# An attention and two feed-forward layers in one kernel: the first batch's pooled keys and queries summed on GpSimd

## The chip, the core and the metric

The kernel runs on one core of a Trainium2 chip. A core has five engines that run side by side: TensorE (PE, the matrix multiplier; PEld is its weight load), VectorE (DVE), ScalarE (ACT), GpSimd (POOL) and SyncE (SP, which here only issues DMAs). They meet at semaphores. The metric is the device time of one execution in microseconds (us).

## The reference

```python
B, H, S, D = 4, 8, 576, 64; factor = 4; Sd = 144; scale = 1/8
# q, k, v: (4, 8, 576, 64) float32
q_d, k_d, v_d = (a.reshape(B, H, Sd, 4, D).mean(axis=3) for a in (q, k, v))   # pooled by fours
out_up = repeat(softmax(scale * q_d @ k_d.T) @ v_d, 4, axis=2)
scores = where(|i - j| < 4, scale * q @ k.T, -1e9)                            # a band of 7 keys
attn   = out_up + softmax(scores) @ v
x = attn.transpose(0, 2, 1, 3).reshape(2304, 512)
h = x @ w_in;    x = (h - tanh(h)) @ w_out        # 512 -> 2048 -> 512
h = x @ w2_in;   x = (h * cos(h)) @ w2_out        # 512 -> 2048 -> 512
```

## The kernel before

The four engine programs are written by hand, each in its own order, and meet at semaphores. (`after(n)` is a semaphore's value once n things are done; every such semaphore starts at a credit of 4.)

**Attention** is cut into 36 units, nine for each batch: five local ones (116 queries, two halves of 58 with 64 keys each) and four pooled ones (72 pooled queries, four heads). A unit goes through `scores` (PE), `top_score` and `maximum` (DVE), `exponentials` (ACT), `guard`, `invert`, `normalise` (DVE), `transposes` (PE), `evacuate` (ACT), `mixes` (PE) and `gather` (DVE, into the tile `x`). The first batch's units come in this order: local blocks 0, 1, 2, 3 (units 0 to 3), four pooled ones (units 4 to 7), local block 4 (unit 8, the ninth; `FIRST = 8`). Units 0 to 8 run as a pipeline by themselves: step k of it does the scores of unit k+1, the mixes of k-2 and the transposes of k-1. The 27 units after them are threaded between the matmuls of the first feed-forward layer.

**The pooled sums.** The pooled tiles `qd`, `kd`, `vd` hold sums of four. For every batch the first of the four parts is loaded by a plain DMA from SP (`load_first_of_four`), and the other three are added by three accumulating DMAs each that GpSimd issues (`add_of_four`), one behind the other, since each reads and writes the same tile. The pooled scores wait for all three of both (`q_summed`, `k_summed`).

**The feed-forward layers** take tiles of 384 tokens and 16 steps s for each tile: `hidden(s)` (12 matmuls) and `contract(s)` (12 matmuls). Every float32 operand is split into a high part and a remainder (`hi`, `lo`), three matmuls for a product. `split_x(t, kc)` makes `xh` on ACT and `xl` on DVE from `x`; the weights' `hi` and `lo` are made on GpSimd (`split_wi`, `split_wo`, 512 columns each piece), except for the first four pieces of `w_in`: their `hi` on ACT (`hi_piece`), two `lo` on GpSimd and two on DVE (`lo_piece`). `hidden(0)` needs all of the first token tile's `xl` (`xl_done`), so the `gather` of unit 7, the last that adds to those tokens. `keep_warm` issues matmuls on zeros whose results nobody reads.

Each engine works strictly in its written order. Around the change this is, on PE: `hidden(0)`, the transposes of unit 8, `hidden(1)`, the mixes of unit 8, the scores of unit 9, `hidden(2)`, `contract(0)`, `hidden(3)`, the transposes of unit 9, `contract(1)`, the mixes of unit 9.

Of the kernel before, what the change touches and what calls it, by code (L numbers as in the profile page):

```python
# [37 lines left out]
MASKS = sorted(set(s for pair in SHIFTS for s in pair))  # L38

# [62 lines left out]
def build(nc, qx, kx, vx, qf, kf, v4, w_in, w_out, w2_in, w2_out, const, out):  # L102
    with ExitStack() as ctx:
        sem = lambda name: ctx.enter_context(nc.semaphore(name))
        KB = 1024
        slab = ctx.enter_context(nc.sbuf_tensor("slab", [P, 803 * 64], F32))
# [34 lines left out]
        vd = at("vd", 196.75, [P, 2, DM], F32)  # L141
        pr_first = [at(f"pr{i}", 57 + 2.25 * i, [P, 576], F32) for i in range(3)]
# [10 lines left out]
        q_first, k_first, v_first = sem("q_first"), sem("k_first"), sem("v_first")  # L153
# [81 lines left out]
        def _(sp):  # L235
# [51 lines left out]
            load_first_of_four(0)  # L287
            load_qk(1)
            load_v(0)
# [66 lines left out]
        def _(pe):  # L356
# [8 lines left out]
            def scores(u):  # L365
# [46 lines left out]
            def mixes(u):  # L412
# [14 lines left out]
                else:  # L427
                    pe.wait_ge(v_summed, 48 * (b + 1))
# [7 lines left out]
            def hidden(s):  # L436
                m, t, c = s // STEPS, s // FC, s % FC

                if s < 2:
                    pe.wait_ge(gathered, after(7))  # L440
                elif s < STEPS:
                    pe.wait_ge(g_done, after(s - 2 + 1))
                elif s < STEPS + 2:
                    pe.wait_ge(gathered, after(NU))
                else:
                    pe.wait_ge(g_done, after(s - 4 + 1))
                n, last = 0, 3 * KC - 1
                for kc in range(KC):
                    if c == 0:
                        pe.wait_ge(xl_done, after(KC * t + kc + 1))  # L450
                    if s == 0 and kc >= 2:
                        pe.wait_ge(lo_dve, after(kc - 1))
                    elif s == 0:
                        pe.wait_ge(wi_split, after(kc + 1))
                    elif t % TILES == 0 and c % 4 == 0:
                        pe.wait_ge(wi_split, after(16 * m + c + kc + 1 - 2))
# [4 lines left out]
                mm.then_inc(h_done, 1)  # L461

            def contract(s):
                m, t, c = s // STEPS, s // FC, s % FC
                first, last = c == 0, c == FC - 1
                if t % TILES == 0 and c % 4 == 0:
                    pe.wait_ge(wo_split, after(16 * m + c + 4))
# [3 lines left out]
                if m == 0:  # L471
                    for j in range(KC):
                        if first and t == 0 and j == 0:

                            pe.wait_ge(gathered, after(FIRST + 1))
# [5 lines left out]
                        for n, (w, gg) in enumerate(((hi, g_hi), (lo, g_hi), (hi, g_lo))):  # L481
                            if j == 0 and n == 2:
# [25 lines left out]
            FILL = {0: 7, 1: 2, 2: 8, 3: 3, 5: 2, 6: 2, 7: 2}  # L508
            for k in range(-1, FIRST + 2):
                if k + 1 <= FIRST:  # L510
# [38 lines left out]
        def _(sc):  # L549
# [70 lines left out]
            def hi_piece(c):  # L620
                sc.wait_ge(wi_ld[0][0], 16 * KC)
                nc.scalar.activation(wi_hi_of(0, c), wi_raw[:, c, :], ACT.Copy).then_inc(hi_act, 1)

            for k in range(FIRST + 2):
# [4 lines left out]
                if k in (6, 7):  # L629
                    hi_piece(2 * k - 12)  # L630
# [352 lines left out]
```

## Time and profile before

| | us |
|---|---|
| median of 3 runs | 938.15 |
| lowest, highest | 937.42, 938.30 |
| the profiled execution | 939.05 |
| its span in the trace | 937.3 |
| TensorE busy | 912.2 (97%) |
| VectorE busy | 540.8 (58%) |
| ScalarE busy | 379.6 (40%) |
| GpSimd busy | 161.3 (17%) |

The span runs from the first recorded instruction to the last; the rest of the profiled execution's time lies around it. Starts in the trace are counted from the span's start. A busy share is an average over the whole span; where the engines wait is read from stretches and from the chain that ended last.

### The profile page before, as it was taken

The numbers are of one execution on the slowest core, as the hardware profiler recorded it, in microseconds if no ns is written. First come the engines' busy times: TensorE is split into PE (matmuls) and PEld (weight loads), VectorE is DVE, ScalarE is ACT, GpSimd is POOL, SyncE is SP. The second block draws the span as 40 slices with busy tenths as digits, with TensorE's granted clock in tenths as the row PEclk, the third lists the DMA queues.
The fourth block names the chain that finished last, engine by engine and source line by source line (L and its number), as shares of the span: only waits on it lengthen the run. The fifth ranks groups of instructions, "written<-read, shape, count | busy, mean of one in ns | idle before, by whom it ended". The sixth has DMA issues, their size and how long they took to land.

```text
span 937.3 us, 15833 instructions
## 1 busy us (share of the span) xinstructions
PE 912.2 (97%) x6266; PEld 845.4 (90%) x6266; DVE 540.8 (58%) x1076; ACT 379.6 (40%) x1043; POOL 161.3 (17%) x162
## 2 busy tenths in 40 slices
PE   7579999999999999999999999999999999999998
PEld 5469999999999999999999999998999989999897
DVE  3485554344444434433235598677677777777765
ACT  4444444344334444333223254353443443444443
POOL 2199900020000200000039960000000000000000
PEclk9789999999999999999999999999999999999999
DMA  9956201382101650020034231000001000000000
GB/s 261 303 199 148 65 1 58 96 169 57 47 1 49 149 126 1 24 80 31 4 123 136 90 113 35 32 3 34 34 1 34 34 1 1 34 1 1 35 1 34
DMA packets 30409, 61.99 MB, mean 66 GB/s; under 512 B 2944, under 2 KB 6144, under 8 KB 30336
## 3 DMA queue, kind: packets, MB, share of 16 engines
q1 hardware_dynamic: 25728, 50.37, 16.1%
q0 software_dynamic: 4608, 10.62, 6.4%
q8 instruction: 49, 0.80, 0.4%
q14 instruction: 24, 0.20, 0.1%
HBM read 51.54 MB, written 9.44 MB: 65 GB/s over the span
## 4 chain that ended last, share of the span: by engine, by line
PE 94%; DMA 3%; DVE 2%; issue 0%; SPq 0%; ACT 0%
PE ps L459 43%; PE ps L484 22%; PE ps L503 21%; DMA qd<-qf_in 3%; PE ps L386 2%; PE ps L424 1%; PE ps L393 1%; PE ps L432 1%; PE ps L402 1%; PE ps L408 1%; DVE xl L766 1%; PE ps L380 0%; DVE pr L715 0%; PE ps L363 0%; DVE stats L690 0%
## 5 line engine op out<-in xcount | busy, mean ns | idle before, releaser
L459 PE MATMUL ps<-xh,wi_hi 128*128 128x384 f32 x768 | 262.3, 342 | 0.5 <-DVE xl L766 0.4
L459 PE MATMUL ps<-xh,wi_lo 128*128 128x384 f32 x768 | 258.2, 336 | 0.0
L459 PE MATMUL ps<-xl,wi_hi 128*128 128x384 f32 x768 | 257.6, 335 | 0.0
L459 PEld LDWEIGHTS ps<-xh,wi_hi 128*128 128x128 f32 x768 | 144.5, 188 | 8.1 <-issue 1.3
L459 PEld LDWEIGHTS ps<-xl,wi_hi 128*128 128x128 f32 x768 | 144.4, 188 | 4.1
L459 PEld LDWEIGHTS ps<-xh,wi_lo 128*128 128x128 f32 x768 | 144.2, 188 | 0.0
L603 ACT ACTIVATE gh<-rem 128x384 fp32r<-128x384 f32 x96 | 50.5, 526 | 212.2 <-PE ps L503 141.3
L484 PE MATMUL ps<-gh,wo_hi 128*128 128x384 f32 x384 | 132.6, 345 | 0.0
L484 PE MATMUL ps<-gl,wo_hi 128*128 128x384 f32 x384 | 128.5, 335 | 0.0
L484 PE MATMUL ps<-gh,wo_lo 128*128 128x384 f32 x384 | 128.4, 334 | 0.0
L773 DVE TENSOR_TENSOR fn<-ps,fn 128x384 f32<-128x384 f32 x96 | 53.2, 554 | 128.7 <-ACT fn L591 128.7
L503 PE MATMUL ps<-wo_hi,gl 128*128 128x512 f32 x288 | 113.9, 396 | 0.0
L503 PE MATMUL ps<-wo_lo,gh 128*128 128x512 f32 x288 | 113.7, 395 | 0.0
L503 PE MATMUL ps<-wo_hi,gh 128*128 128x512 f32 x288 | 112.0, 389 | 0.0
L591 ACT ACTIVATE fn<-ps 128x384 f32<-128x384 f32 x96 | 47.5, 495 | 155.2 <-PE ps L459 155.2
L789 DVE TENSOR_SCALAR fn<-ps 128x384 f32<-128x384 f32 x96 | 53.3, 555 | 63.8 <-PE ps L459 63.8
L781 DVE TENSOR_TENSOR gl<-fn,gh 128x384 fp32r<-128x384 f32 x96 | 58.8, 612 | 42.4 <-ACT gh L603 42.1
L563 ACT ACTIVATE pr_all<-ps,stats 128x64 f32<-128x64 f32 (+1 forms) x176 | 55.6, 337 | 66.6 <-DVE stats L696 66.6
L484 PEld LDWEIGHTS ps<-gh,wo_hi 128*128 128x128 f32 x384 | 72.1, 188 | 3.1 <-issue 1.5
L603 ACT ACTIVATE gh<-fn 128x384 fp32r<-128x384 f32 x96 | 50.7, 528 | 58.2 <-DVE fn L773 57.8
L484 PEld LDWEIGHTS ps<-gh,wo_lo 128*128 128x128 f32 x384 | 72.2, 188 | 0.0
L484 PEld LDWEIGHTS ps<-gl,wo_hi 128*128 128x128 f32 x384 | 72.1, 188 | 0.0
(81 smaller groups left out, 1169.3 us busy)
## 6 DMA issues: line engine op xcount, KB each, us to landing
wi_raw<-w_in_in SPq DMA_DIRECT2D x32, 256.0 KB, 4.3
wo_raw<-w_out_in SPq DMA_DIRECT2D x8, 1024.0 KB, 7.8
qb<-qx_in SPq DMA_DIRECT2D x20, 256.0 KB, 3.8
kb<-kx_in SPq DMA_DIRECT2D x20, 256.0 KB, 5.7
vb<-vx_in SPq DMA_DIRECT2D x20, 256.0 KB, 3.0
y_between<-stage SPq DMA_DIRECT2D x6, 768.0 KB, 4.4
x<-y_between SPq DMA_DIRECT2D x6, 768.0 KB, 4.9
out<-stage SPq DMA_DIRECT2D x18, 256.0 KB, 2.1
```

What stands on the lines that cost most here:

```text
L386: mm = MM(ps[rows, bank + slot // 4, slot % 4 * KW:(slot % 4 + 1) * KW], qb[i][rows, cols], kb[i][rows, cols], start=False, stop=(slot % 4 ...
L393: mm = MM(ps[0:QH, bank + h4 % 2, (h4 // 2) * SD:(h4 // 2 + 1) * SD], qd[rows, pair, n * QH:(n + 1) * QH], kd[rows, pair, :], start=True, ...
L402: mm = nc.tensor.transpose(ps[:, bank + pair // 2, (pair % 2) * P:(pair % 2 + 1) * P], p_u[:, pair * P:(pair + 1) * P], eye_f)
L459: mm = MM(ps[:, h_bank(s), 0:NT], w, xx[:, kc, :], start=(n == 0), stop=(n == last))
L484: mm = MM(ps[:, j, 0:NT], w[:, c % 4, cols], gg[:, :], start=(first and n == 0), stop=(last and n == 2))
L503: mm = MM(ps[:, out_bank(t, j), :], gg[:, cols], w[:, c % 4, :], start=(first and n == 0), stop=(last and n == 2))
L563: e = nc.scalar.activation(p_u[0:n, c * w:(c + 1) * w], src, ACT.Exp, scale=scale, bias=negmax[0:n, u % 2, c:c + 1], accum_out=sums[0:n, u ...
L591: nc.scalar.activation(fn[s % 2][:, :], ps[:, h_bank(s), 0:NT], ACT.Tanh).then_inc(f_done, 1)
L603: nc.scalar.activation(gh[s % 3][:, :], g[:, :], ACT.Copy).then_inc(gh_done, 1)
L773: nc.vector.tensor_tensor(fn[s % 2][:, :], h, fn[s % 2][:, :], ALU.subtract).then_inc(g_done, 1)
L781: nc.vector.tensor_tensor(gl[s % 3][:, :], g[:, :], gh[s % 3][:, :].bitcast(F32), ALU.subtract).then_inc(gl_done, 1)
L789: nc.vector.tensor_scalar(fn[s % 2][:, :], ps[:, h_bank(s), 0:NT], 1.0 / TWO_PI, MAGIC, ALU.mult, ALU.add).then_inc(u_done, 1)
```

## The change

For the first batch, the pooled keys and queries are no longer loaded and accumulated by DMA. GpSimd adds them out of the local blocks' own tiles: a `groups_of_four` table says which pooled columns each half of each block holds; for each of the five blocks and two halves, one instruction adds neighbours into `pair_sums`, and a second adds those into `kd` or `qd`: 40 instructions. The host therefore fills the queries of a half up to 64 columns. The pooled values of that batch go through two plain loads (`vd`, `v_other`), one accumulating DMA onto each, and two additions on GpSimd. The loads are issued in another order, unit 8's block among the first, and `load_first_of_four(1)` with its waits comes ahead of `load_wo(0, 1)`. Unit 8's `top_score` moves behind the first tile's `split_x` on DVE, and its exponentials behind two `hi` pieces of `w_out` on ACT; two of the four pieces of `hidden(0)` and `hidden(1)` come ahead of its transposes on PE, and its mixes behind `hidden(2)`. The first `w_in` pieces' `lo` is made by halves: columns 0 to 255 on DVE, the others on GpSimd behind `xl_done`. The `hi` of the first `w_out` pieces and of two more groups of `w_in` pieces moves from GpSimd to ACT. The zeroing of `warm` moves from DVE to GpSimd, and the six warm matmuls ahead of `hidden(0)` become two.

```diff
+Q_GROUPS = groups_of_four([q0 for halves in HALVES for q0, _, _ in halves])
+K_GROUPS = groups_of_four([k0 for halves in HALVES for _, _, k0 in halves])
@@ sync: loads
             load_qk(0)
-            load_first_of_four(0)
             load_qk(1)
+            load_qk(2)
+            sp.dma_start(vd[...], v4[0, 0]).then_inc(v_first, 16)
             load_v(0)
-            load_qk(2)
+            load_qk(3)
+            sp.dma_start(v_other[0:QH, :], v4[0, 1]).then_inc(v_second, 16)
             load_v(1)
-            load_qk(3)
+            load_qk(8)
             load_v(2)
+            load_wi(0, 0, w_in)
             load_v(3)
-            load_wi(0, 0, w_in)
-            load_qk(8)
+            load_wo(0, 0, w_out)
             load_v(8)
-            load_wo(0, 0, w_out)
             load_wi(0, 1, w_in)
+            sp.wait_ge(qk_summed, after(4))
             load_qk(9)
+            load_first_of_four(1)
             load_wo(0, 1, w_out)
             load_v(9)
-            load_first_of_four(1)
             load_wi(0, 2, w_in)
+            sp.wait_ge(v_added, after(2))
             load_wo(0, 2, w_out)
@@ tensor: scores of a pooled unit
-                    pe.wait_ge(q_summed, 48 * (b + 1))
-                    pe.wait_ge(k_summed, 48 * (b + 1))
+                    if b == 0:
+                        pe.wait_ge(qk_summed, after(4 * NL))
@@ tensor: hidden and the order behind the first pipeline
-            def hidden(s):
+            def hidden(s, parts=range(KC)):
-                    if s == 0 and kc >= 2:
-                        pe.wait_ge(lo_dve, after(kc - 1))
+                    if s < 2:
+                        pe.wait_ge(lo_dve, after(kc + 1))
+                if k == FIRST + 1:
+                    hidden(0, range(0, 2))
-            keep_warm(6, banks(5))
+            keep_warm(2, banks(5))
-            hidden(0)
+            hidden(0, range(2, 4))
+            hidden(1)
             transposes(FIRST)
-            hidden(1)
-            mixes(FIRST)
             for s in range(STEPS):
                 attention(2 * s)
                 hidden(s + AHEAD)
+                if s == 0:
+                    mixes(FIRST)
@@ vector: the last steps of the first pipeline
-                if k + 1 <= FIRST:
+                if k + 1 < FIRST:
                     top_score(k + 1)
                     maximum(k + 1)
+                if k == FIRST - 1:
+                    for c in range(KC):
+                        lo_piece(c)
                 if k == FIRST:
-                    lo_piece(2)
-                    lo_piece(3)
-            for kc in range(KC):
-                split_x(0, kc)
+                    split_x(0, 0)
+                    split_x(0, 1)
+            split_x(0, 2)
+            split_x(0, 3)
+            top_score(FIRST)
+            maximum(FIRST)
             guard(FIRST)
@@ gpsimd
+            def sums_of_block(u, turn):
+                i, n = LBUF[u], UNITS[u][2]
+                gp.wait_ge(qk_ld[i], 32)
+                for hf in range(2):
+                    for src, dst, groups in ((kb[i], kd, K_GROUPS), (qb[i], qd, Q_GROUPS)):
+                        g0, gn, at_ = groups[2 * n + hf]
+                        four = src[:, :].rearrange("p (a h k) -> p a h k", a=PAIRS, h=2)[:, :, hf, at_:at_ + FACTOR * gn]
+                        four = four.rearrange("p a (g e o) -> p a g e o", e=2, o=2)
+                        two = pair_sums[turn % 2][:, :, 0:gn, :]
+                        TT(two, four[:, :, :, :, 0], four[:, :, :, :, 1], ALU.add).then_inc(pair_summed, 1)
+                        turn += 1
+                        gp.wait_ge(pair_summed, after(turn))
+                        TT(dst[:, :, g0:g0 + gn], two[:, :, :, 0], two[:, :, :, 1], ALU.add).then_inc(qk_summed, 1)
-            for f in range(1, FACTOR):
-                add_of_four(0, f)
+            sums_of_block(0, 0)
+            sums_of_block(1, 4)
+            gp.dma_start(vd[...], v4[0, 2], accum_op=ALU.add).then_inc(v_summed, 16)
+            sums_of_block(2, 8)
+            gp.dma_start(v_other[0:QH, :], v4[0, 3], accum_op=ALU.add).then_inc(v_summed, 16)
+            sums_of_block(3, 12)
+            sums_of_block(8, 16)
```

GpSimd at the start of its program. Before, its first work is the accumulating DMAs (`kd`, `qd`, `vd`), and its first arithmetic comes behind nine of them:

```order
L885 UNCONDITIONAL_BRANCH [waits barrier_Pool_Activation_PE_DVE_SP_gather]
L899 DMA kd<-kf_in 128x576 [waits k_first]
L904 DMA qd<-qf_in 128x576 [waits q_first]
L909 DMA vd<-v_in 72x1024 [waits v_first]
L899 DMA kd<-kf_in 128x576 [waits k_summed]
...
L929 ISA
L929 TENSOR_TENSOR wi_lo<-wi_raw,wi_hi 128x512 [waits hi_act] x2
```

Now, at the same place (`kb_86`, `qb_81` are unit 0's keys and queries):

```order
L949 MEMSET warm 128x512
L963 ISA
L963 TENSOR_TENSOR pair_sums_100<-kb_86 128x128 [waits qk_ld0]
L966 TENSOR_TENSOR kd<-pair_sums_100 128x4x16 [waits pair_summed]
L963 TENSOR_TENSOR pair_sums_101<-qb_81 128x128
L966 TENSOR_TENSOR qd<-pair_sums_101 128x4x16 [waits pair_summed]
...
L1014 DMA vd<-v_in 72x1024 [waits v_first]
...
L1017 DMA v_other<-v_in 72x1024 [waits v_second]
```

The three rounds of DMAs have become 20 pairs of small additions in a row, each second one waiting for its first, with the DMAs of the values among them; the setup row (ISA) that stands ahead of GpSimd's first addition now comes right behind the start.

VectorE at the end of the first pipeline. Before (`pr_101` is unit 7's softmax, the two-part rows on `x` are gathers, `pr_all` is unit 8's):

```order
L715 TENSOR_TENSOR pr_101<-pr_101,stats 72x576 [waits inverted]
L754 TENSOR_TENSOR x<-x,ps 128x2x288 [waits gathered,mixed]
L761 TENSOR_TENSOR wi_lo<-wi_raw,wi_hi 128x512 [waits hi_act] x2
L754 TENSOR_TENSOR x<-x,ps 128x2x176 [waits gathered,mixed]
L756 COPY x<-ps 128x2x112
L766 TENSOR_TENSOR xl_67<-x,xh_65 128x384 [waits xh_done] x4
L703 TENSOR_SCALAR stats<-stats 128x8 [waits exped]
```

Now (`pr_104` is unit 7's):

```order
L815 TENSOR_TENSOR wi_lo<-wi_raw,wi_hi 128x256 [waits hi_act] x4
...
L769 TENSOR_TENSOR pr_104<-pr_104,stats 72x576 [waits inverted]
L808 TENSOR_TENSOR x<-x,ps 128x2x288 [waits gathered,mixed]
L821 TENSOR_TENSOR xl_67<-x,xh_65 128x384 [waits xh_done] x2
L808 TENSOR_TENSOR x<-x,ps 128x2x176 [waits gathered,mixed]
L810 COPY x<-ps 128x2x112
L821 TENSOR_TENSOR xl_67<-x,xh_65 128x384 [waits xh_done] x2
L744 TENSOR_REDUCE stats<-ps 128x8 [waits scored]
```

The `lo` pieces now stand ahead of unit 7's normalise instead of between the two gathers, two of the `xl` ahead of the last gather, and unit 8's maximum behind all of them.

TensorE around unit 8's mixes (`vb_95`) and unit 9's scores (`kb_86`, `qb_81`). Before:

```order
L424 MATMUL ps<-pr_all,vb_95 64x58 [waits v_ld4,evacuated]
...
L380 MATMUL ps<-mask_r,eye_r 128x256 [waits qk_ld0,gathered]
...
L386 MATMUL ps<-kb_86,qb_81 64x64 x16
L459 MATMUL ps<-xh_65,wi_hi 128x384 [waits g_done]
...
L484 MATMUL ps<-gh_71,wo_hi_60 128x384 [waits gathered,gh_done,wo_split]
```

Now:

```order
L426 MATMUL ps<-eye_r,pr_all 128x128 [waits normed]
...
L401 MATMUL ps<-mask_r,eye_r 128x256 [waits qk_ld0,gathered]
...
L407 MATMUL ps<-kb_86,qb_81 64x64 x16
L488 MATMUL ps<-xh_65,wi_hi 128x384 [waits wi_split,g_done]
...
L448 MATMUL ps<-pr_all,vb_95 64x58 [waits v_ld4,evacuated]
...
L517 MATMUL ps<-gh_71,wo_hi_60 128x384 [waits gathered,gh_done,wo_split]
```

Unit 8's mixes have gone from ahead of unit 9's scores to behind `hidden(2)`, right ahead of `contract(0)`. On VectorE the gather of unit 8 stands ahead of unit 9's maximum in both kernels.

## Rows read from the trace of the kernel before

**Rows 1.** The page, busy time by engine, and the chain that ended last

```profile
PE 912.2 (97%) x6266; PEld 845.4 (90%) x6266; DVE 540.8 (58%) x1076; ACT 379.6 (40%) x1043; POOL 161.3 (17%) x162
...
PE 94%; DMA 3%; DVE 2%; issue 0%; SPq 0%; ACT 0%
```

**Rows 2.** Busy time by stretch: us of each engine (x records), granted clock, DMA share, GB/s

```profile
0.00:25.00 25.00, 16.78 (x197) 13.27 (x197) 7.85 (x22) 11.81 (x66) 6.48 (x12) 0.93 0.97 267
25.00:32.00 7.00, 0.04 (x2) 0.07 (x2) 0.00 (x0) 0.35 (x3) 1.70 (x2) 0.50 1.09 280
32.00:38.40 6.40, 6.40 (x87) 4.67 (x87) 3.44 (x8) 2.03 (x9) 0.00 (x0) 0.50 1.03 351
...
52.00:59.00 7.00, 6.14 (x34) 5.13 (x35) 6.94 (x9) 4.26 (x19) 6.75 (x6) 0.51 0.34 80
...
75.00:400.00 325.00, 324.97 (x2799) 307.39 (x2798) 148.80 (x317) 136.53 (x481) 57.00 (x59) 1.00 0.28 68
```

**Rows 3.** The chain in order of time, first 78 us: start, length, what

```profile
8.46 8.47 DMA qd<-qf_in
...
24.98 6.89 DMA qd<-qf_in
...
31.96 1.24 PE ps L393 x8
...
46.10 1.58 DVE pr L715
...
50.57 1.51 DVE pr L715
...
55.35 0.52 DVE x L754
...
56.18 4.71 DVE xl L766 x4
...
63.19 0.66 PE ps L402 x4
...
70.37 2.08 PE ps L484 x12
...
74.53 0.60 PE ps L402 x4
...
77.22 0.62 PE ps L424 x32
```

**Rows 4.** TensorE in order of time: start, length, instruction [idle before]

```profile
6.03 0.63 PE L380 MATMUL ps<-mask_r,eye_r 128*128 128x256 f32 x2
...
19.75 0.47 PE L380 MATMUL ps<-mask_r,eye_r 128*128 128x256 f32 x2 [0.91 <-DMA kb<-kx_in]
```

**Rows 5.** GpSimd in order of time

```profile
0.24 0.10 POOL L954 MEMSET const-float32-0.0<- 128x1 f32 x1 [0.24 <-issue]
...
27.62 0.86 POOL L909 DMA_DIRECT2D vd<-v_in  x1 [1.77 <-DMA vd<-v_in]
44.57 2.50 POOL L929 TENSOR_TENSOR wi_lo<-wi_raw,wi_hi 128x512 fp32r<-128x512 f32 x2 [16.09 <-ACT wi_hi L622]
47.05 1.11 POOL L921 TENSOR_SCALAR wo_hi<-wo_raw 128x512 fp32r<-128x512 f32 x1
48.24 1.26 POOL L923 TENSOR_TENSOR wo_lo<-wo_raw,wo_hi 128x512 fp32r<-128x512 f32 x1
```

**Rows 6.** VectorE in order of time

```profile
23.15 0.69 DVE L715 TENSOR_TENSOR pr<-pr,stats 128x512 f32<-128x512 f32 x1
...
52.66 2.64 DVE L761 TENSOR_TENSOR wi_lo<-wi_raw,wi_hi 128x512 fp32r<-128x512 f32 x2
...
68.12 0.68 DVE L744 TENSOR_TENSOR x<-x,ps 128x232 f32<-128x232 f32 x2
```

**Rows 7.** ScalarE in order of time

```profile
43.85 1.15 ACT L622 ACTIVATE wi_hi<-wi_raw 128x512 fp32r<-128x512 f32 x2
...
70.03 0.31 ACT L563 ACTIVATE pr_all<-ps,stats 128x64 f32<-128x64 f32 x1 [2.42 <-DVE stats L696]
```

More of the change, by code:

```diff
@@ L38, with groups_of_four @@
 MASKS = sorted(set(s for pair in SHIFTS for s in pair))
+def groups_of_four(starts):
+    found, first = [], 0
+    for start in starts:
+        end = min((start + KW) // FACTOR, SD)
+        found.append((first, end - first, first * FACTOR - start))
+        first = end
+    return found
+Q_GROUPS = groups_of_four([q0 for halves in HALVES for q0, _, _ in halves])
+K_GROUPS = groups_of_four([k0 for halves in HALVES for _, _, k0 in halves])
 UNITS = [("local", 0, n, 0) for n in range(4)] + [("pooled", 0, i, hs) for hs in range(2) for i in range(2)] + [("local", 0, 4, 0)]
@@ L141, in build @@
         vd = at("vd", 196.75, [P, 2, DM], F32)
+        pair_sums = [at(f"pair_sums{i}", 200.75 + 0.5 * i, [P, PAIRS, 16, 2], F32) for i in range(2)]
+        v_other = at("v_other", 96, [P, 2 * DM], F32)
         pr_first = [at(f"pr{i}", 57 + 2.25 * i, [P, 576], F32) for i in range(3)]
@@ L388, in scores @@
                 else:
[L389 to L390 removed]
+                    if b == 0:
+                        pe.wait_ge(qk_summed, after(4 * NL))
+                    else:
+                        pe.wait_ge(q_summed, 48 * b)
+                        pe.wait_ge(k_summed, 48 * b)
                     for h4 in range(4):
@@ L427, in mixes @@
                 else:
-                    pe.wait_ge(v_summed, 48 * (b + 1))
+                    if b == 0:
+                        pe.wait_ge(v_added, after(2))
+                    else:
+                        pe.wait_ge(v_summed, 32 + 48 * b)
                     for h4 in range(4):
@@ L465, in contract @@
                 first, last = c == 0, c == FC - 1
-                if t % TILES == 0 and c % 4 == 0:
-                    pe.wait_ge(wo_split, after(16 * m + c + 4))
+                if t % TILES == 0:
+                    pe.wait_ge(wo_split, after(16 * m + c + 1))
                 pe.wait_ge(gh_done, after(s + 1))
@@ L471, in contract @@
                 if m == 0:
-                    for j in range(KC):
-                        if first and t == 0 and j == 0:
+                    order = (2, 3, 0, 1) if s == 0 else range(KC)
+                    for j in order:
+                        if s == 0 and j == 2:
+                            pe.wait_ge(gathered, after(FIRST))
+                        if s == 0 and j == 0:
                             pe.wait_ge(gathered, after(FIRST + 1))
@@ L481, in contract @@
                         for n, (w, gg) in enumerate(((hi, g_hi), (lo, g_hi), (hi, g_lo))):
-                            if j == 0 and n == 2:
+                            if j == order[0] and n == 2:
                                 pe.wait_ge(gl_done, after(s + 1))
@@ L628, in _ @@
                     exponentials(k)
-                if k in (6, 7):
-                    hi_piece(2 * k - 12)
-                    hi_piece(2 * k - 11)
-            for kc in range(KC):
-                split_x(0, kc)
+                if k in (5, 6):
+                    hi_of_in(0, 2 * k - 10)
+                    hi_of_in(0, 2 * k - 9)
+                if k == FIRST:
+                    split_x(0, 0)
+                    split_x(0, 1)
+            split_x(0, 2)
+            split_x(0, 3)
+            hi_of_out(0, 0)
+            hi_of_out(0, 1)
             exponentials(FIRST)
```

96 lines of the change are left out of this document (66 added, 30 removed).

## The prediction

> **What bounds the kernel now.** Read the page first: TensorE is busy 912 of 937 us and makes up 94% of the chain that ended last [rows 1]. By stretches, TensorE is busy without a gap from 75 us on (324.97 of 325.00 us) at the full granted clock [rows 2]. So nothing in this change can pay behind 75 us, except by making TensorE wait where it does not now; all that there is to win or lose lies ahead. There the stretches show one hole: from 25 to 32 us TensorE has 0.04 us of work, at half clock, while the DMA engines are full (1.09) [rows 2]. The chain in order of time names what it waits for: accumulating DMAs of `qd`, one behind the other, the first at 8.46 and the last landing at 31.87, and then the pooled scores of unit 4 at 31.96 [rows 3]. Behind them the chain alternates between TensorE and VectorE up to 75 us, and its costliest pieces on VectorE are two normalises of 1.58 and 1.51 us and the four `xl` of the first tile, 4.71 us [rows 3]. I take two marks: T4, the start of unit 4's scores (31.96), and X, the end of the last `xl` (60.88). From X the steady stage follows; its last doubtful places are the transposes of unit 9 (74.53, so X + 13.65) and its mixes (77.22, X + 16.3) [rows 3].
>
> **T4: the pooled sums.** Removed are nine loads or accumulations of keys, queries and their waits from the path. Added are 40 additions on GpSimd, in 20 pairs: the first of a pair writes about 120 elements a partition (4 pairs of heads x 15 groups x 2), the second about 60. The trace has no so small addition on GpSimd. The nearest is 128x512: two in 2.50, one in 1.26 us [rows 5]. In proportion to the elements a pair would cost 0.30 + 0.15 = 0.45 us; if every instruction cost as much as the large one, 2.5 us: these are the ends. Between dependent instructions 0.08 us pass (47.05 + 1.11 to 48.24) [rows 5]. GpSimd's smallest instruction in the trace, one element, takes 0.10 us [rows 5]. I take 0.15 us fixed for each, an estimate from that row with something for the many short runs of an operand, and 2.2 ns an element ((1.27 - 0.15)/512): 0.41 + 0.28 + twice 0.08 = 0.85 us a pair, 17.0 us for 20. This is nearest to the proportional end, because a large part of the row is clearly streaming. Two DMAs are issued among the pairs, 0.86 us each [rows 5]: 1.8 us with their waits. The first block is there at about 6 us (6.03 is its first use on TensorE [rows 4]). Ahead of the first addition the order has a setup row, which before fell into an idle time of 16.09 us ahead of the first addition [rows 5], so its cost is hidden there: it may be nothing, or some us; I take 1 us beyond the data. VectorE's softmax of the local units runs at the same time and the two slow each other (below): 1 us. T4 = 6 + 1 + 17 + 1.8 + 1 = 26.8, say 27.
>
> Is the data there by then? Block 4 (unit 8's) is now fifth in the queue, with 3.9 MB loaded up to its end and up to 0.6 MB of accumulation beside it; at 267 to 280 GB/s [rows 2] that is 16 us, with the start and the landing 20 us. GpSimd reaches it at about 23. Block 3 landed at 19.75 before [rows 4] and comes at 14 now, so data is not the bound unless a pair costs under 0.7 us. The values: the second accumulation is issued at about 19, lands some 8 us later (the chain's cost 8.47 and 6.89 [rows 3]), and with two additions of 1.27 us `v_added` is there at 30; the mixes of unit 4 want it ten us after T4. Hidden.
>
> So T4 moves from 32 to 27: **5.0 us gained**, bounds 23.5 (fast pairs, the data decides) to over 50. The clock behind T4 stays as it is: the idle time ahead of it is about as long, and TensorE again spends its first 6.4 busy us at half clock [rows 2].
>
> The rules of the Trainium skill on this engine are worse than my value. GPSIMD Engine Reference, section 3.1, has a two-input addition of 2048 elements at 4497 ns; with the 1.27 us of this trace for 512 that is a slope of 2.1 ns and 0.2 us fixed, an estimate of 0.95 us a pair, T4 at 29 instead of 27. Its section 4.1 says to keep elementwise work off this engine; here it is the only one with time to spare.
>
> **From T4 to X.** Three things leave VectorE's path; old times are those of the trace of before. GpSimd was busy from 44.57 on with `lo` and `hi` pieces [rows 5], and a normalise that costs 0.69 us with GpSimd idle [rows 6] took 1.58 and 1.51 [rows 3]; now GpSimd waits for `xl_done` in this stretch. The two `lo` pieces, 2.64 us [rows 6], stood between the gathers of units 6 and 7; four half-sized ones (256 of 512 columns, about 0.4 us each by the 0.69 row [rows 6], 1.5 in all) now stand ahead of unit 7's normalise. The four `xl` took 4.71 us [rows 3], 1.2 each; without GpSimd beside them 0.55 each (384 of 512 columns of the same 0.69), and two of them are done ahead of the last gather. Against that, TensorE puts six matmuls of `hidden(0)` (1.0 us, 1.9 at half clock) ahead of unit 7's mixes, so its gather comes no earlier than now, at about 55.4 to 56 in old times, even though unit 7's softmax is 0.8 us earlier. The rest (gather 0.9, `xh` and `xl` of two pieces 1.7) ends at 58.5 in old times. X comes 2.4 us closer to T4: **2.4 us gained**, bounds 1 to 3.6 (at half or full clock).
>
> **Behind X.** Unit 8's softmax starts only at X: maximum 1.2 us, exponentials 2.5, guard to normalise 1.8 (GpSimd is busy again): transposes at X + 5.5, where they were at X + 2.3 [rows 3]. TensorE has `hidden(1)` to do meanwhile, until X + 2.7, and then waits almost 3 us. Transposes 0.4 to 0.6, scores of unit 9 1.5, `hidden(2)` 2.1 and the moved mixes 0.6 put `contract(0)` at X + 10.2, against 70.37 = X + 9.5 [rows 3]: 0.7 us late. Then comes the costly edit. Unit 8's mixes stand behind `hidden(2)`, and on VectorE its gather (0.68 us [rows 6]) stands ahead of unit 9's maximum. Before, unit 9's exponentials began at 70.03 [rows 7], as `contract(0)` did; now gather 0.7, maximum 1.2 come behind the mixes, and they begin 1.9 us behind `contract(0)`'s start, end at + 4.4 and are normalised at + 6.2. TensorE has `contract(0)` and `hidden(3)` to cover 4.2 of that. The transposes of unit 9 come at X + 16.4 instead of 13.65: 2.7 us. Behind it ScalarE has two more `hi` copies (1.15 us for two [rows 7]) ahead of the evacuation that unit 9's mixes wait for: 0.8 us. **3.5 us lost**, bounds 0.5 (the softmax finds cover that I don't see) to 5.
>
> All else I cost at nothing: `w_out` group 1 is loaded behind unit 7's mixes, 4 us for 1 MB, and wanted by GpSimd some 20 us later; the split pieces for `hidden(4)` are done about as TensorE comes to them, the tightest of these covers, 1 us if it fails; the shorter warm-up (six to two) stood in a wait.
>
> **The sum.** 5.0 + 2.4 - 3.5 = 3.9 us off the profiled execution's 939.05, whose span is 937.3: 935.15. That execution lies 0.9 us above the median of the runs, 938.15, so the forecast for the median is **934.3 us**.
>
> **Rivals.** (a) The pairs cost 0.7 us or less and the exchange behind X is nearly even: T4 at 24, 8 us gained there and 1 behind: 929. For it: streaming dominates the large addition; against: forty dependent small instructions. (b) The setup ahead of the first addition takes several us. By the rows it is hidden in 16.09 us [rows 5] and could be anything below. With 3 us beyond the data instead of 1, T4 is 29 and the time 936.3; with 0.1 us more a pair as well, T4 is 31 and the time 938.3. The same GPSIMD page, section 2.1, has about 6 us for the first call of freshly loaded code; begun at 3 us that would end at 9, this rival's milder form. (c) The gain in front is given back behind: the wait of almost 3 us ahead of unit 8's transposes lets the clock fall, as it had fallen for 52 to 59 us (0.51 [rows 2]); a stage of 6.8 us at half clock loses 3.4: 937.7. (d) The other side: GpSimd becomes the bound. A pair costs 1.3 us, because rows of 15 groups stream worse than one of 512; T4 = 6 + 1 + 26 + 1.8 + 1 = 36, four us later than now, and 2.4 gained and 3.5 lost behind it: 943.3. It decides from 1.05 us a pair on, where T4 is 31 and the 3.9 us are gone. For it: no row shows a small strided addition, and a fixed cost of 0.5 us each would be enough; against: the 0.08 us between instructions and the 0.10 of the smallest.
>
> **How the numbers follow.** Chances: the forecast 0.40, (a) 0.19, (b) 0.14, (c) 0.14, (d) 0.13. A change of 0.2% (1.9 us) is about what a measurement of this kernel can tell: faster is below 936.3, slower above 940.0. Faster: 0.40 + 0.19 + half of (b) and a little of (c) = 0.68; same: the rest of (b) and most of (c), 0.19; slower: (d), 0.13. The range leaves out the best part of (a) and most of (d): 928.5 to 940.5. The forecast's own range is 932 to 936.5.
>
> **What would show it.** T4 is the start of the first pooled scores on TensorE, at 27, and GpSimd's forty additions last 0.4 and 0.28 us, without a wait for loads in blocks 1 to 3. A first addition later than 7 us shows (b). The chain ahead of T4 then runs over GpSimd and not over DMAs. X is T4 + 26.5; VectorE's normalises of units 6 and 7 take under 0.9 us and its `xl` 0.55. TensorE waits about 3 us ahead of unit 8's transposes and about 2 ahead of unit 9's. The forecast is wrong if T4 is over 30 or TensorE waits anywhere behind 80 us.

## The result, and the profile after

| | before | after |
|---|---|---|
| median, us | 938.25 (6 runs) | 935.29 (6 runs) |
| lowest, highest | 937.42, 939.45 | 934.14, 937.47 |
| ratio to before | | 0.9968 [0.9953, 0.9983] |
| the profiled execution, its span | 939.05, 937.3 | 937.47, 935.7 |

The change makes the kernel 3.0 us faster. The forecast was 934.3. The profiled execution of after is the slowest of its six, so its marks lie late; where that matters, the executions of the experiments with the same code stand beside it.

The page of after has TensorE as busy as before, but the share of the chain has moved: DMA 3% to 1%, VectorE 2% to 3%, ScalarE 0% to 2% [rows 1].

```profile
PE 914.1 (98%) x6264; PEld 846.6 (90%) x6264; DVE 541.5 (58%) x1077; ACT 385.3 (41%) x1055; POOL 160.5 (17%) x188
...
PE 92%; DVE 3%; ACT 2%; DMA 1%; issue 1%; POOL 1%; SPq 1%; ACTq 0%; DVEq 0%
```

Busy time by stretch, columns as in [rows 2]. A granted clock of 1.00 is TensorE's upper level (2.4 GHz), 0.50 its lower (1.2 GHz):

```profile
0.00:25.00 25.00, 16.26 (x206) 13.10 (x207) 7.60 (x21) 12.05 (x67) 16.68 (x48) 0.90 0.95 273
25.00:32.00 7.00, 6.91 (x87) 4.77 (x84) 4.77 (x11) 2.03 (x9) 2.01 (x2) 0.50 0.83 308
...
52.00:59.00 7.00, 6.72 (x26) 6.13 (x26) 3.91 (x7) 3.59 (x20) 6.74 (x9) 0.59 0.97 339
...
66.00:73.00 7.00, 4.73 (x57) 4.09 (x55) 2.65 (x6) 5.58 (x23) 1.87 (x2) 1.00 1.03 333
...
80.00:400.00 320.00, 317.22 (x2699) 299.62 (x2697) 150.41 (x310) 134.77 (x470) 53.17 (x54) 1.00 0.26 65
```

The hole at 25 to 32 us is filled. There are two new ones: TensorE has 4.73 us of work in 66 to 73, and 2.8 us are missing behind 80 us, where before it waited nowhere. TensorE in order of time names both; the last row is unit 11's transposes, a place ahead of which before had no wait (they began there at 100.90):

```profile
24.21 1.24 PE L417 MATMUL ps<-kd,qd 64*72 64x144 f32 x8 [5.36 <-POOL qd L966]
...
58.15 0.65 PE L426 MATMUL ps<-eye_r,pr_all 128*128 128x128 f32 x4 [0.28 <-DVE pr_all L769]
...
69.56 0.66 PE L426 MATMUL ps<-eye_r,pr_all 128*128 128x128 f32 x4 [2.09 <-DVE pr_all L769]
...
72.49 0.69 PE L448 MATMUL ps<-pr_all,vb 64*64 64x58 f32 x32 [0.18 <-ACT pr_all L610]
...
99.19 0.66 PE L426 MATMUL ps<-eye_r,pr_all 128*128 128x128 f32 x4 [2.22 <-DVE pr_all L769]
```

T4 is 24.21 instead of 31.96 [rows 3]. I call the starts of the transposes of units 8, 9 and 11 T8, T9 and T11. From T11 to the end of the span nearly every kernel here takes 836.4 us (937.3 - 100.90, 935.7 - 99.19; only e2 and e7 below take more, 838.0 and 837.6), so what a kernel gains or loses is done by T11, and the distance between marks is the right ruler. The lead over before is 7.75 us at T4, 4.9 at T9 (74.47 against 69.56) and 1.7 at T11.

GpSimd's additions (a pair is L963, L966) start as the first load lands, and the last waits are for the values' DMAs:

```profile
5.12 0.40 POOL L963 TENSOR_TENSOR pair_sums<-kb 128x128 f32<-128x128 f32 x1 [3.39 <-DMA kb<-kx_in]
5.60 0.29 POOL L966 TENSOR_TENSOR kd<-pair_sums 128x64 f32<-128x64 f32 x1
5.85 0.40 POOL L963 TENSOR_TENSOR pair_sums<-qb 128x128 f32<-128x128 f32 x1
...
12.10 1.00 POOL L1014 DMA_DIRECT2D vd<-v_in  x1 [1.31 <-DMA vd<-v_in]
...
17.07 0.85 POOL L1017 DMA_DIRECT2D v_other<-v_in  x1 [0.59 <-DMA v_other<-v_in]
...
23.80 0.26 POOL L966 TENSOR_TENSOR qd<-pair_sums 128x48 f32<-128x48 f32 x1
```

VectorE between T4 and X, the end of the last `xl` (51.16 + 1.03 = 52.19), and behind it:

```profile
42.51 1.42 DVE L815 TENSOR_TENSOR wi_lo<-wi_raw,wi_hi 128x256 fp32r<-128x256 f32 x4
...
44.25 0.75 DVE L769 TENSOR_TENSOR pr<-pr,stats 72x576 f32<-72x576 f32 x1
...
49.75 0.52 DVE L808 TENSOR_TENSOR x<-x,ps 128x352 f32<-128x352 f32 x1 [3.14 <-PE ps L459]
...
51.16 1.03 DVE L821 TENSOR_TENSOR xl<-x,xh 128x384 fp32r<-128x384 f32 x2 [0.59 <-ACT xh L622]
...
63.33 0.67 DVE L798 TENSOR_TENSOR x<-x,ps 128x232 f32<-128x232 f32 x2
...
87.76 5.10 DVE L836 TENSOR_TENSOR gl<-fn,gh 128x384 fp32r<-128x384 f32 x1
92.79 0.68 DVE L744 TENSOR_REDUCE stats<-ps 128x8 f32<-128x512 f32 x1
```

The normalise takes 0.75 us and an `xl` 0.5, as forecast (1.5 and 1.2 before [rows 3]). The row at 87.76 is the surprise. It is a `gl` of 384 columns, which takes 0.56 us elsewhere in this trace; here it takes 5.10, and unit 11's maximum behind it comes late. Beside it GpSimd has four two-input instructions without a gap:

```profile
86.48 5.96 POOL L1004 TENSOR_TENSOR wi_lo<-wi_raw,wi_hi 128x512 fp32r<-128x512 f32 x4
91.46 1.87 POOL L997 TENSOR_SCALAR wo_hi<-wo_raw 128x512 fp32r<-128x512 f32 x1
```

ScalarE's exponentials of unit 9 begin at 65.87, 2.9 us behind `contract(0)` (62.97) and not with it, as before [rows 3, 7]:

```profile
65.87 0.31 ACT L600 ACTIVATE pr_all<-ps,stats 128x64 f32<-128x64 f32 x1 [2.41 <-DVE stats L750]
```

### The profile page after: what moved, and what is told of

Same layout as the page of the kernel before. It is cut to its first block, busy times and chain, and to the rows that moved or that the text cites. A ratio compares the mean times of both kernels' runs of the same rounds, so it can differ in the third digit from the quotient of the medians.

```text
span 935.7 us, 15898 instructions
## 1 busy us (share of the span) xinstructions
PE 914.1 (98%) x6264; PEld 846.6 (90%) x6264; DVE 541.5 (58%) x1077; ACT 385.3 (41%) x1055; POOL 160.5 (17%) x188
## 3 DMA queue, kind: packets, MB, share of 16 engines
q1 hardware_dynamic: 25524, 50.08, 16.4%
## 4 chain that ended last, share of the span: by engine, by line
PE 92%; DVE 3%; ACT 2%; DMA 1%; issue 1%; POOL 1%; SPq 1%; ACTq 0%; DVEq 0%
PE ps L488 42%; PE ps L536 21%; PE ps L517 21%; PE ps L407 2%; PE ps L417 1%; DMA v_other<-v_in 1%; PE ps L459 1%; PE ps L448 1%; PE ps L426 1%; PE ps L432 1%; ACT pr_all L600 1%; DVE gl L836 1%; DVE stats L744 0%; PE ps L384 0%; POOL pair_sums L963 0%
## 5 line engine op out<-in xcount | busy, mean ns | idle before, releaser
L836 DVE TENSOR_TENSOR gl<-fn,gh 128x384 fp32r<-128x384 f32 x96 | 64.2, 669 | 42.4 <-ACT gh L640 42.2
```

Source lines behind the costliest of these rows:

```text
L836: nc.vector.tensor_tensor(gl[s % 3][:, :], g[:, :], gh[s % 3][:, :].bitcast(F32), ALU.subtract).then_inc(gl_done, 1)
```

## The experiments

All times are medians of five or six runs (e3 twelve, e10 four); the ratio to before, with its interval, compares the kernels, since each group of runs had its own runs of before (medians 938.3 to 939.1). Marks are of one profiled execution each, whose granted clock differs from one to the next.

| kernel | median | ratio [95%] | T4 | X | T8 | T9 | T11 |
|---|---|---|---|---|---|---|---|
| before | 938.25 | 1 | 31.96 | 60.88 | 63.19 | 74.47 | 100.90 |
| after | 935.29 | 0.9968 [0.9953, 0.9983] | 24.21 | 52.19 | 58.15 | 69.56 | 99.19 |
| e1 sums only | 930.57 | 0.9908 [0.9893, 0.9922] | 22.59 | 51.29 | 53.60 | 64.85 | 92.05 |
| e2 order only | 944.18 | 1.0050 [1.0034, 1.0065] | 31.05 | 57.55 | 63.51 | 74.93 | 104.62 |
| e3 mixes ahead | 935.74 | 0.9970 [0.9955, 0.9985] | 23.15 | 49.48 | 55.44 | 66.87 | 96.49 |
| e4 alternating | 931.40 | 0.9917 [0.9901, 0.9933] | 24.12 | 49.35 | 55.31 | 66.73 | 93.58 |
| e5 row broken | 934.50 | 0.9948 [0.9936, 0.9960] | 23.18 | 49.90 | 55.86 | 67.28 | 96.26 |
| e6 maximum 9 | 931.89 | 0.9924 [0.9912, 0.9937] | 21.83 | 48.68 | 54.64 | 63.88 | 93.89 |
| e7 softmax 8 | 934.98 | 0.9949 [0.9936, 0.9962] | 23.32 | 50.30 | 51.99 | 69.92 | 96.50 |
| e8 gather first | 930.05 | 0.9906 [0.9892, 0.9919] | 23.83 | 47.34 | 53.29 | 64.99 | 91.85 |
| e9 row drained | 932.77 | 0.9933 [0.9918, 0.9948] | 22.32 | 49.04 | 55.00 | 66.42 | 94.90 |
| e10 both halves | 925.77 | 0.9863 [0.9851, 0.9876] | 23.43 | 46.32 | 49.55 | 61.74 | 88.16 |

**The two halves apart.** e1 is the kernel before with the sums on GpSimd and the new loads; the order of all engines behind T4 is the old one. e2 is the changed kernel with the old DMA sums and old loads.

```diff
 # e1, gpsimd of before
-            for f in range(1, FACTOR):
-                add_of_four(0, f)
+            sums_of_block(0, 0)
+            ...
+            sums_of_block(8, 16)
 # e2, gpsimd of after: the reverse, and sync's loads as before
```

> Only the first half of the change: the pooled sums on GpSimd, the two accumulations of the values and the new order of the loads; everything behind (unit 8's softmax, its mixes, the split of the weights) stands as before the change. Theory 1 (the sums gain what they bring forward T4, 32.0 to 24.2 us, and the new order behind T4 loses): T4 at 24.2, X at T4 + 28.9 = 53.1, and 938.2 - 7.8 = 930.5 us, 4.8 faster than the changed kernel. Theory 2 (the time is lost by the loads: w_out group 1 behind unit 7's mixes, the first of four of batch 1 ahead of it, and not by the order on the engines): 935, like the changed kernel, with the wait of TensorE at 97 us still there.

> Only the other half: the pooled sums by accumulating DMAs and the loads as before the change, but unit 8's softmax behind the first tile's split, its mixes behind hidden(2), the weights' high parts on ScalarE and the remainders in a row on GpSimd. Theory 1: T4 at 32 as before, and a loss behind it as in the changed kernel: 938.2 + 4.8 = 943, with waits of TensorE ahead of the transposes of unit 9 (2 us) and of unit 11 (2 us). Theory 2 (the loads lose it): 938 or, by my own sum for this half (2.4 gained, 3.5 lost), 939.

By the medians of this group (before: 938.63) the sums alone gain 8.1 us and the new order costs 5.6; by the ratios it is 8.6 and 4.7. e1 takes the new order of the loads together with the sums, so no run tells these two apart. In e2 as in after TensorE waits for unit 9's softmax and again ahead of unit 11's transposes (2.24 us), and in e1 it does neither. The rows of unit 9, first e1, then e2:

```profile
64.85 0.66 PE L426 MATMUL ps<-eye_r,pr_all 128*128 128x128 f32 x4
```

```profile
74.93 0.66 PE L420 MATMUL ps<-eye_r,pr_all 128*128 128x128 f32 x4 [2.11 <-DVE pr_all L760]
```

**Unit 8's mixes.** The prediction held their place behind `hidden(2)` to be the costly edit.

```diff
                 attention(2 * s)
+                if s == 0:
+                    mixes(FIRST)
                 hidden(s + AHEAD)
-                if s == 0:
-                    mixes(FIRST)
```

> The changed kernel with one move: unit 8's mixes stand between unit 9's scores and hidden(2) instead of behind hidden(2). Theory 1 (unit 8's gather, waiting for these mixes, holds unit 9's maximum on VectorE, and that makes TensorE wait 2.1 us ahead of unit 9's transposes): the gather ends at about 61.5 instead of 64.0, that wait and the one ahead of unit 9's mixes go, 2 us faster: 933.3, less if the wait only moves to another place. Rival (the softmax of unit 9 is late because of GpSimd beside it, its row of 1.19 us for a small scaling): no change, 935.

No difference. The mixes come at T8 + 1.7 instead of T8 + 4.2, but the gather does not: on VectorE it stands behind the `gl` of step 1, and then come the maximum and its `TENSOR_SCALAR`.

```profile
59.75 0.97 DVE L836 TENSOR_TENSOR gl<-fn,gh 128x384 fp32r<-128x384 f32 x1 [0.59 <-ACT gh L640]
60.63 0.67 DVE L798 TENSOR_TENSOR x<-x,ps 128x232 f32<-128x232 f32 x2
61.23 0.68 DVE L744 TENSOR_REDUCE stats<-ps 128x8 f32<-128x512 f32 x1
61.94 1.19 DVE L750 TENSOR_SCALAR stats<-stats 128x8 f32<-128x8 f32 x1
```

The wait of 2.09 us at T9 stays to the hundredth.

**The four `lo` pieces in a row.** The change moved the `hi` of the third `w_in` group to ScalarE, which leaves GpSimd four `lo` directly behind each other. e4 gives that group back to GpSimd, `hi` and `lo` in turn (`split_wi`); the four `hi_of_in(2, ...)` on ScalarE go too, which the diff here leaves out.

```diff
-            for c in range(KC):
-                lo_of_in(2, c, 13 + c)
+            split_wi(0, 2)
```

> The changed kernel, but for the third group of w_in GpSimd makes the high part and the remainder in turn again (a one-input and a two-input instruction alternating), instead of four two-input ones in a row behind ScalarE's high parts. Theory 1 (four two-input instructions of GpSimd in a row keep a two-input one of VectorE out until they end: its remainder of g took 5.10 us instead of 0.56 at 87.8): that row falls to at most 1.3 us, the 2.2 us wait of TensorE ahead of unit 11's transposes goes, 1 to 2 us faster: 933.5 to 934. Rival (the row is long for another reason, ScalarE's high parts or the DMAs of 85 to 86 us): the row stays above 3 us and the time at 935.

VectorE's `gl` takes 0.56 us, the wait ahead of T11 is gone, and the kernel is 3.9 us faster (expected: 1 to 2). First VectorE, then GpSimd beside it:

```profile
84.62 0.56 DVE L833 TENSOR_TENSOR gl<-fn,gh 128x384 fp32r<-128x384 f32 x1
```

```profile
83.67 1.98 POOL L987 TENSOR_SCALAR wi_hi<-wi_raw 128x512 fp32r<-128x512 f32 x1
85.73 1.27 POOL L989 TENSOR_TENSOR wi_lo<-wi_raw,wi_hi 128x512 fp32r<-128x512 f32 x1
```

Two runs ask what it is in the alternation that lets VectorE in. e5 puts a small one-input instruction behind each `lo`; e9 adds none, but lets each `lo` wait until the one before has ended. Both leave the `hi` on ScalarE.

```diff
 # e5
                 lo_of_in(2, c, 13 + c)
+                nc.gpsimd.tensor_scalar(pair_sums[0][:, c, :, 0], warm[:, 0:16].bitcast(F32), 1.0, 1.0, ...)
 # e9, in lo_of_in
+                if n == 2 and c:
+                    gp.wait_ge(wi_split, after(8 + c))
```

> The changed kernel with one small TENSOR_SCALAR (128x16) put behind each of the four `lo` pieces of the third w_in group on GpSimd; the `hi` of that group stays on ScalarE. Theory 1 (two-input instructions of GpSimd that stand directly behind each other keep a two-input instruction of VectorE out until the row ends, and that is what costs the 3.9 us between 935.3 and 931.4): VectorE's `gl` beside the row takes under 1.5 us instead of 5.10, no wait ahead of unit 11's transposes, 931.9 us (four small instructions and the two copies more on ScalarE cost at most 0.5). Theory 2 (the copies on ScalarE, which the alternating order also took away, delayed the exponentials): `gl` is short but the time stays at 935. Theory 3 (any load of GpSimd slows it, whatever the order): `gl` still takes 4 us or more, 935.

The small instructions change nothing: GpSimd's records still overlap (here 84.20 + 2.28 is behind 85.64), and VectorE is held until the row ends. First VectorE, then GpSimd:

```profile
85.48 5.65 DVE L836 TENSOR_TENSOR gl<-fn,gh 128x384 fp32r<-128x384 f32 x1
```

```profile
84.20 2.28 POOL L1004 TENSOR_TENSOR wi_lo<-wi_raw,wi_hi 128x512 fp32r<-128x512 f32 x1
85.46 1.20 POOL L1039 TENSOR_SCALAR pair_sums<-warm 128x16 f32<-128x16 f32 x1
85.64 2.26 POOL L1004 TENSOR_TENSOR wi_lo<-wi_raw,wi_hi 128x512 fp32r<-128x512 f32 x1
```

> The changed kernel with one wait more on GpSimd ahead of the second, third and fourth `lo` piece of the third w_in group: each waits for the one before it to have ended (a count of `wi_split`). Nothing else is changed, no instruction is added, and the `hi` stay on ScalarE. In the run with small instructions in between, GpSimd's records still overlapped and VectorE's `gl` still took 5.65 us, so what counts is not the kind of the instruction in between. Theory 1 (VectorE gets in only where GpSimd is idle for a moment, as it is when an instruction waits for the end of the one before it): the four pieces no longer overlap, some 1.3 us each with 0.08 between, `gl` takes under 1.6 us, the wait of 2.2 us ahead of unit 11's transposes goes, and the time is 932 to 933. Theory 2 (VectorE gets in only beside a single-input instruction of full size): `gl` still takes 4 us or more and the time stays at 934.5 to 935.3.

With the same four instructions on the same engine, only each waiting for the end of the last, the `gl` takes 1.26 us, and the wait at T11 is gone. e9 keeps ScalarE's copies, so they are not what makes TensorE wait there. First VectorE, then GpSimd, whose four now take 6.31 us instead of 5.96:

```profile
85.85 1.26 DVE L836 TENSOR_TENSOR gl<-fn,gh 128x384 fp32r<-128x384 f32 x1
```

```profile
83.36 6.31 POOL L1006 TENSOR_TENSOR wi_lo<-wi_raw,wi_hi 128x512 fp32r<-128x512 f32 x4
```

From T10 to T11 (unit 10's transposes are at 83.07, 80.22, 80.79 and 81.24) after takes 16.12 us, e4 13.36, e5 15.47, e9 13.66: the row's price is 2.5 to 2.8 us. By the medians e4 gains 3.9 and e9 2.5 (the interval of e9 lies just below that of after, and overlaps e4's). What the two differ by is mostly the granted clock in the traces: in e9 it is at 0.50 in 66.4 to 69.5 us, behind the wait at T9, and from T9 to T10 e9 takes 14.82 us where e4 takes 13.49 at 1.00. The six runs of after split the same way, 934.1 to 934.4 us at a mean clock of 0.989 to 0.991 and 936.2 to 937.5 at 0.985 to 0.987; e4's five are all at 0.988 to 0.990. Whether ScalarE's copies cost a part of what is left stays open. No run has a row of one-input instructions of full size, so that it takes two inputs on GpSimd is not shown.

**Unit 9's and unit 8's softmax.** Both runs build on e4. e6 moves unit 9's maximum on VectorE ahead of the `gl` of step 1; e7 does unit 8's whole softmax earlier.

```diff
 # e6, vector
                 g_of_h(s + AHEAD)
+                if s == -1:
+                    top_score(FIRST + 1)
+                    maximum(FIRST + 1)
                 ...
                 g_lo(s + AHEAD)
 # e7, tensor (and: maximum ahead of the first xl, exponentials ahead of the last xh)
             hidden(0, range(2, 4))
+            transposes(FIRST)
             hidden(1)
-            transposes(FIRST)
+            mixes(FIRST)
```

> The kernel with the alternating third group (931.4), and besides unit 9's maximum moved on VectorE ahead of the `gl` of step 1, and so ahead of unit 8's gather. Theory 1 (the 2.09 us that TensorE waits ahead of unit 9's transposes come from VectorE's order: maximum behind `gl` and gather, although the scores are there 4 us earlier): exponentials of unit 9 start near 60.7 instead of 63.03, the wait of 2.09 us goes wholly, and the time is 929.3. Theory 2 (something else is as late: ScalarE with its two `hi` copies, or the mixes of unit 8, which must have read `pr_all`): exponentials start at 62.5 or later, the wait stays over 1.5 us, 931.

The mechanism held: unit 9's exponentials begin at 59.86, T9 comes at T8 + 9.24 instead of 11.42, without a wait. The time did not move. In its place TensorE waits for unit 10's keys, whose load SyncE issues at 57.28, when unit 9's scores are done, behind five groups of weights (46.60 to 53.27):

```profile
71.32 0.47 PE L401 MATMUL ps<-mask_r,eye_r 128*128 128x256 f32 x2 [1.85 <-DMA kb<-kx_in]
```

Behind that wait TensorE's granted clock is at 0.50 in 72.8 to 75.9 us (in e4 it is 1.00 there), so T9 to T10 takes 16.80 us instead of 13.49, more than the wait alone.

> The kernel with the alternating third group, and unit 8's softmax early: its maximum on VectorE ahead of the first two `xl`, its exponentials on ScalarE ahead of the last two `xh`, its transposes on TensorE between the two halves of the first `hidden` and `hidden(1)`, its mixes behind `hidden(1)`. Theory 1 (the late softmax of unit 8 is what the prediction's 3.5 us behind X come from): unit 8's transposes come at X + 1 instead of X + 6, gather of unit 8 before 58, unit 9's exponentials near 60.5, the wait of 2.09 us ahead of its transposes goes, 929.3. Theory 2 (only VectorE's order around unit 9's maximum counts): the maximum still stands behind `gl` of step 1, so the wait ahead of unit 9's transposes is still over 1 us and the time above 930.3. Theory 3 (the exponentials in front of `xh` delay X by over 0.5 us): X later than 50.8 and that much is lost.

Unit 8's transposes come at X + 1.7, and the kernel is 3.0 (by the ratios) to 3.6 us slower than e4. All of VectorE's work shifts, and the `gl` of step 1 falls beside another row of GpSimd's `lo` pieces; TensorE's `contract(0)` then waits for the gather behind it. None of my theories had that. VectorE, GpSimd, TensorE:

```profile
57.91 6.54 DVE L832 TENSOR_TENSOR gl<-fn,gh 128x384 fp32r<-128x384 f32 x1 [0.59 <-ACT gh L639]
```

```profile
58.09 3.51 POOL L1004 TENSOR_TENSOR wo_lo<-wo_raw,wo_hi 128x512 fp32r<-128x512 f32 x2
60.58 3.45 POOL L1000 TENSOR_TENSOR wi_lo<-wi_raw,wi_hi 128x512 fp32r<-128x512 f32 x2
```

```profile
65.10 0.45 PE L517 MATMUL ps<-gh,wo_hi 128*128 128x384 f32 x1 [3.43 <-DVE x L794]
```

**From T4 to X.** e8 is e4 with unit 7's mixes ahead of the six matmuls of `hidden(0)`, and the four halved `lo` behind unit 7's normalise (left out of the diff here).

```diff
-                if k == FIRST + 1:
-                    hidden(0, range(0, 2))
                 if 0 <= k - 2:
                     mixes(k - 2)
+                if k == FIRST + 1:
+                    hidden(0, range(0, 2))
```

> The kernel with the alternating third group, and the six matmuls of `hidden(0)` behind unit 7's mixes instead of ahead of them, the four halved `lo` pieces behind unit 7's normalise instead of ahead of it. Theory 1 (these two orders are why X came only 0.94 us closer to T4 instead of 2.4): the gather of unit 7 comes 1.2 to 1.6 us earlier, X at T4 + 25 to T4 + 25.8 instead of T4 + 26.2 to 28. The end moves less, since the `hidden` steps fill TensorE up to unit 8's transposes: 931.0. Theory 2 (the gather is bound by the half clock of mixes and transposes, not by the order): X moves by less than 0.5 us and the time stays at 931.4 or rises.

X comes at T4 + 23.5, 1.7 us closer than in e4, for both moves together. The gather of unit 7 no longer waits (3.14 us in after, 2.47 in e4), and TensorE now waits for unit 8's softmax, as the prediction had forecast for the changed kernel:

```profile
44.91 0.51 DVE L805 TENSOR_TENSOR x<-x,ps 128x352 f32<-128x352 f32 x1
...
46.31 1.03 DVE L818 TENSOR_TENSOR xl<-x,xh 128x384 fp32r<-128x384 f32 x2 [0.59 <-ACT xh L622]
```

```profile
53.29 0.66 PE L426 MATMUL ps<-eye_r,pr_all 128*128 128x128 f32 x4 [2.48 <-DVE pr_all L766]
```

The median is 1.35 us below e4's; the intervals overlap.

**The better version.** e10 takes e1, and of the change's order only what stands ahead of X (with `split_x` on ScalarE as on VectorE); the earlier load of unit 10's keys and queries is new. The diff here leaves some smaller lines out.

```diff
 # vector of e1
+                if k == FIRST:
+                    lo_piece(2)
+                    lo_piece(3)
                 ...                       # maximum, gather
                 if k == FIRST:
-                    lo_piece(2)
-                    lo_piece(3)
-            for kc in range(KC):
-                split_x(0, kc)
+                    split_x(0, 0)
+                    split_x(0, 1)
+            split_x(0, 2)
+            split_x(0, 3)
 # gpsimd
+            gp.wait_ge(xl_done, after(KC))
             split_wo(0, 0)
 # sync
             load_wo(0, 2, w_out)
+            load_qk(FIRST + 2)
             load_wi(0, 3, w_in)
```

> The kernel with the sums alone on GpSimd and the order behind T4 as before (930.6), and besides: VectorE's two `lo` pieces ahead of the gather of unit 6, the first two `xh` and `xl` between the last two gathers, GpSimd's pieces of w_out and of the second w_in group held back until the last `xl`, and the load of unit 10's keys and queries ahead of two groups of weights. Unit 8's maximum, transposes and mixes stand where they stood before the change. Theory 1 (the change's order wins between T4 and X and loses behind X, and the two can be had apart): X at T4 + 24.5, unit 8's transposes at X + 2.5, unit 9's at X + 13.8, no wait for a load ahead of unit 10's scores: 927.5. Theory 2 (GpSimd, held back by 10 us, is late with the pieces that `contract(0)` and `hidden(4)` want): TensorE waits for `wo_split` or `wi_split` by 1 to 4 us between 55 and 75 us, 930 to 932.

e10 is 12.7 us faster than before and 9.5 faster than after; it makes several moves at once, and no run prices them singly. X is at T4 + 22.9, and TensorE keeps its full clock from 32 us on. Its waits:

```profile
PE ps L418 <- POOL qd L939: 5.1, 1, 5.1
PE ps L427 <- DVE pr_all L745: 3.2, 2, 2.3
PE ps L385 <- POOL warm L922: 1.8, 1, 1.8
PE ps L460 <- ACT pt L601: 1.5, 2, 0.7
...
PE ps L402 <- DMA kb<-kx_in: 0.3, 1, 0.3
```

The 0.3 us is for an early block (at 14.73 us); unit 10's scores, at 67.2, wait for no load (0.52 in e1). Nothing waits for a split: holding GpSimd back by 10 us cost TensorE nothing. T8 and T9 still wait 2.3 and 0.8 us for VectorE, so X + 2.5 and X + 13.8 were too early by 0.7 and 1.6, and X, 1.6 earlier than expected, made up for it.

## Why the prediction came out right

That the time was right is luck: two errors of about 3 us cancelled. The gain at T4 was 2.75 us larger than forecast, and the loss behind X 3.5 us.

**T4: 5.0 us forecast, 7.75 measured, mis-sized.** In the ten profiled executions with these sums T4 lies at 21.8 to 24.2, and after's is the latest. The pairs start 0.73 us apart (5.12, 5.85) where I had 0.85: the durations were nearly mine (0.40 and 0.29 against 0.41 and 0.28), but the second overlaps the first of the next pair. That is 2.4 us for 20 pairs. The start at 5.12 instead of 7 adds 1.9: no setup cost is visible beyond the 3.39 us in which GpSimd waits for that load, so rival (b) is out. That the chain runs over GpSimd was right, that no load is waited for was not quite: 1.31 and 0.59 us go to the values, which takes the start's gain back. Rival (a) had T4 = 24, as measured, and failed behind it ("1 behind"). (d) is out by a wide margin. The estimate from the Trainium skill (GPSIMD Engine Reference, section 3.1), 0.95 us a pair, was on the dear side against 0.73. Section 4.1 of the Trainium skill's GPSIMD Engine Reference gives elementwise additions to VectorE. No run here tries that; on GpSimd, in place of the DMAs, they gained the 8 us of e1.

**From T4 to X: 2.4 us forecast, 0.94 in the profiled execution, 2.3 on average.** In the six executions whose code up to X is that of after (after, e3, e4, e5, e6, e9) X - T4 is 28.0, 26.3, 25.2, 26.7, 26.9 and 26.7; the forecast was 26.5. The profiled one of after is the slowest: its clock is at 0.50 for all of 25 to 32, where e4's is at 0.80. The step that held the gather back was named rightly (the six matmuls ahead of unit 7's mixes); e8, which moves them and the four halved `lo`, is 1.7 us closer than e4 and 3.1 closer than the mean of the six.

**Behind X: 3.5 us forecast, 7.0 measured, mis-sized and partly another cause.** From X to T11 before takes 40.0 us, after 47.0 and e3 47.0. Up to T9 it is 3.8 us, where the prediction had 2.7: T8 at X + 6.0 (forecast X + 5.5), T9 at X + 17.4 (X + 16.4) with a wait of 2.09 (forecast: about 2). The further 0.8 us of the forecast, at unit 9's mixes, is a wait of 0.18. The reason given for the last part was wrong: "the costly edit", the mixes behind `hidden(2)`, costs nothing (e3). The maximum of unit 9 was late through VectorE's own order (e6), and what hid behind it is a load that is as late. The other 3.2 us come between T9 and T11 (2.9 of them from T10 on), where I had cost everything at nothing and had set "TensorE waits anywhere behind 80 us" as a sign of error. It did, by 2.2 us, so by the prediction's own sign its mechanism was incomplete: the step that failed is "All else I cost at nothing", and what stood there is the row of four `lo`, 2.5 to 2.8 us. Of the `hi` pieces moved to ScalarE I had looked at what was added to ScalarE, and not at what the removal left on GpSimd.

Rival (c), the clock, is half right: between 45 and 59 us it is at 0.50 and 0.59, and the matmuls ahead of T8 start 0.32 us apart instead of 0.17, but they end 0.28 us before T8 could begin, where the forecast had a wait of about 3. The softmax of unit 8 covers the loss: T8 is at X + 5.96 in after, e3, e4, e5, e6 and e9 alike, with waits from 0.22 to 1.50 us. And the clock was at 0.50 before that wait, so the wait is not what lowered it.

## What to carry to other kernels

When an instruction is taken off one engine, read what now stands back to back there, and who works beside it. A difference between two kernels is best read at a mark from which both run alike (here T11, 836.4 us from the end), segment by segment over several executions, because a single profiled one may be off by 2 us. And before removing a wait, ask for the next: in e6 a load, in e7 another row of GpSimd's was as late as what was removed.

## What the runs showed of the hardware

- Four two-input instructions of GpSimd that follow each other without a gap keep a two-input instruction of VectorE out until the row ends: 5.10 us (after), 5.13 (e2), 5.09 (e3), 5.65 (e5), 6.54 (e7) for one that takes 0.56. Small one-input instructions in between don't help (e5). Waiting for the end of each instruction does: 1.26 us (e9), at 0.35 us more for the row. So does alternating with one-input instructions of full size (0.56 us, e4).
- Small strided additions on GpSimd are cheap: 0.40 us for 128x128, 0.28 for 128x60, and a pair whose second waits for the first every 0.73 us (5.12 to 5.85 in after).
- The first addition of GpSimd began as its load landed (5.12), 3.39 us behind its memset; no setup beyond those 3.39 us shows.
- TensorE's granted clock ahead of T8 differs between executions and orders: in 45 to 52 us it is 0.50 in after, e4 and e7, 0.83 in e8, and 1.00 in e10. In the 7 us before, TensorE was busy for 4.31, 4.59, 4.27, 5.51 and 5.53 us. No run changes that alone, so the cause is not shown.
- Behind a wait of TensorE of about 2 us the granted clock was at 0.50 in two executions (e9 in 66.4 to 69.5 us, e6 in 72.8 to 75.9). Behind the same wait at T9 it stayed at 1.00 in after, e3, e4 and e5.
